# Hashed attention: one pair of heads at a time, maxima in PSUM, one low part per pair

### What is the reference?

```python
q_bits = (np.einsum('bhsd,dk->bhsk', q, proj) > 0)          # 6 bits, k likewise
mask = q_bucket[:, :, :, None] == k_bucket[:, :, None, :]
scores = np.where(mask, scale * np.matmul(q, k.transpose(0, 1, 3, 2)), -1000000000.0)
scores = scores - np.max(scores, axis=-1, keepdims=True)
attn = np.exp(scores)
attn = attn / (np.sum(attn, axis=-1, keepdims=True) + 1e-09)
return np.matmul(attn, v)
```

### What does the change do?

- Hashing moves into the loop: `hash_pair(p)` stands ahead of the loop for pairs 0 and 1, and for pairs 2 to 7 at unit 8 of the loops of heads 1, 3, 5, 7, 9, 11. It uses banks 2 and 3, and alternates between q (partitions 0 to 31) and k (32 to 63). `pair_in` and `bits` have two buffers each.
- The low part of q and of k is formed once per pair over 128 partitions, in the pair's buffer (`query_low(p)`, `key_low(p)`), and DMAs copy it to each head's tile (`load_lower`). The loads of a head are split: `load_words`, `load_upper`, `load_value`, `load_bits` (now two DMAs), `load_lower`.
- Row maxima are written to PSUM, into columns 400 and up of banks 0 and 2. `maxima` writes them into a wide tile of 25 columns a query tile, whose zeros make each 24-column window the masked layout. `turn_maxima` does six transposes instead of one, and the placing is a plain copy by ScalarE after exponential 9; the mask `diag` goes, the constants shrink from 1,047 to 279 columns.
- `value_sum_rows` has two instructions, both out of PSUM, instead of three; the denominators also lie in PSUM.
- The preset of the value tiles covers one column instead of all.

```diff
 
 SCORE_AT = [0, 1, 3, 4, 5, 6]
 VALUE_AT = [3, 4, 6, 7, 9, 10]
-SUM_AT, MAX_AT = 7, 9
+SUM_AT, HASH_AT, MAX_AT, BITS_AT = 7, 8, 9, 3
+HASH_PAIR = 1
+R_COL, DEN_COL = 400, 400
 
 DVE_TILE = 3
 
 T_START, T_COUNT, T_EXPERT = 0, 12, 24
+
+
+def hash_slot(p):
+    return 2 * p - 3
+
+
+def tiles_taken(h, t):
+
+    return T * h + t + 2 + min((h + 1) // 2, PAIRS - 1)
 
...
+        pair_up = [x[:, :, :].bitcast(BF16).rearrange("p k (n two) -> p k n two", two=2)[:, :, :, 1] for x in pair_in]
...
+        max_of = max_wide[:, :].rearrange("p (t a c) -> p t a c", a=2, c=FLAG_ROWS + 1)
+        max_tile = max_wide[:, 0:T * FLAG_ROWS].rearrange("p (t r) -> p t r", r=FLAG_ROWS)
+        turned = bank(T_BANK)[:, 0:SEQ // 2].bitcast(BF16)
+        row_max = psum[:, S_BANK:S_BANK + 4:2, R_COL:R_COL + T // 2].rearrange("p a t -> p t a")
...
-            def load_head(h):
+            def load_words(h):
 
                 b, a = h % BUFS, h % 2
-                rows = qk[h // 2, a * D:(a + 1) * D]
                 if h >= BUFS:
                     sp.wait_ge(u_ready, h - BUFS + 1)
-                sp.dma_start(head[b][0:D, QB:KB + 1, :], rows).then_inc(score_in[b], 16)
-                for side in range(2):
-                    sp.dma_start(head[b][side * D:(side + 1) * D, MA:SA + 1, :], rows).then_inc(parts_in[b], 16)
-                sp.dma_start(value[b][:, :, 0:D], v[h]).then_inc(value_in[b], 16)
+                sp.dma_start(head[b][0:D, QB:KB + 1, :], qk[h // 2, a * D:(a + 1) * D]).then_inc(score_in[b], 16)
+
+            def load_upper(h):
+
+                b, a = h % BUFS, h % 2
+                for side, kind in enumerate((MA, SA)):
+                    sp.dma_start(head[b][side * D:(side + 1) * D, kind, :], qk[h // 2, a * D:(a + 1) * D, side, :])\
+                        .then_inc(parts_in[b], 16)
+
+            def load_lower(h):
+
+                b, a, i = h % BUFS, h % 2, h // 2 % 2
+                sp.wait_ge(q_lo_ready, h // 2 + 1)
+                sp.wait_ge(k_lo_ready, h // 2 + 1)
+                for side, kind in enumerate((SA, MA)):
+                    sp.dma_start(head[b][side * D:(side + 1) * D, kind, :], pair_in[i][a * D:(a + 1) * D, 1 - side, :])\
+                        .then_inc(parts_in[b], 16)
+
+            def load_value(h):
+                sp.dma_start(value[h % BUFS][:, :, 0:D], v[h]).then_inc(value_in[h % BUFS], 16)
 
             def load_bits(h):
 
-                b, n = h % BUFS, h // SET_HEADS
-                row = SET_ROWS * (h // 2 % PAIR_SET) + HASHES * (h % 2)
-                sp.wait_ge(bits_ready, n + 1)
-                sp.dma_start(head[b][BIT_ROW:BIT_ROW + HASHES, QB:KB + 1, :], bits[n][row:row + HASHES, :, :])\
-                    .then_inc(score_in[b], 16)
+                b, i, row = h % BUFS, h // 2 % 2, HASHES * (h % 2)
+                sp.wait_ge(bits_ready, h // 2 + 1)
+                for which, kind in enumerate((QB, KB)):
+                    sp.dma_start(head[b][BIT_ROW:BIT_ROW + HASHES, kind, :],
+                                 bits[i][BAND * which + row:BAND * which + row + HASHES, :]).then_inc(score_in[b], 16)
 
...
+            def load_pair(p):
+                if p >= 2:
+                    for h in (2 * p - 4, 2 * p - 3):
+                        sp.wait_ge(parts_in[h % BUFS], 64 * (h // BUFS + 1))
+                sp.dma_start(pair_in[p % 2][:, :, :], qk[p]).then_inc(pair_loaded[p % 2], 16)
+
+            load_pair(0)
+            sp.wait_ge(zeroed, 1)
+            sp.dma_start(proj2[0:64, 0:BITS], proj).then_inc(proj_in, 16)
+            sp.dma_start(proj2[64:128, HASHES:HASHES + BITS], proj).then_inc(proj_in, 16)
             sp.dma_start(cst[:, :], consts).then_inc(cst_in, 16)
+            load_words(0)
+            load_upper(0)
             sp.wait_ge(heads_zeroed, 2)
-            load_head(0)
-            for i in range(PAIR_SET, PAIRS):
-                load_pair(i)
-            load_head(1)
+            load_value(0)
             load_bits(0)
+            load_lower(0)
+            load_pair(1)
+            load_words(1)
             load_bits(1)
+            load_upper(1)
+            load_lower(1)
+            load_value(1)
+            load_words(2)
+            load_upper(2)
+            load_pair(2)
+            load_bits(2)
+            load_lower(2)
+            load_value(2)
...
-            for h in range(2, NH):
-                load_head(h)
+            for h in range(3, NH):
+                load_words(h)
+                load_upper(h)
+                load_value(h)
                 load_bits(h)
+                load_lower(h)
+                if h % 2 and h // 2 + 2 < PAIRS:
+                    load_pair(h // 2 + 2)
...
-            def hash_set(n):
-                for m in range(PAIR_SET):
-                    i = PAIR_SET * n + m
-                    pe.wait_ge(pair_loaded[i], 16)
+            def hash_pair(p):
+
+                pe.wait_ge(pair_loaded[p % 2], 16 * (p // 2 + 1))
+                if p:
+                    pe.wait_ge(max_ready, 2 * p - 1)
+                for half in range(2):
                     for which in range(2):
-                        for half in range(2):
-                            o = bank(4 * n + 2 * which + half)[SET_ROWS * m:SET_ROWS * (m + 1), 0:HALF]
-                            last = mm(o, proj2[:, :], pair_in[i][:, which, half * HALF:(half + 1) * HALF],
-                                      start=True, stop=True)
+                        o = bank(S_BANK + 2 * HASH_PAIR + half)[BAND * which:BAND * (which + 1), 0:HALF]
+                        last = mm(o, proj2[:, :], pair_in[p % 2][:, which, half * HALF:(half + 1) * HALF],
+                                  start=True, stop=True)
                 last.then_inc(hashed, 1)
...
             def score_tile(h, t):
 
-                b, n = h % BUFS, T * h + t
+                b = h % BUFS
                 if t == 0:
-                    pe.wait_ge(score_in[b], 32 * (h // BUFS + 1))
-                if n >= 2:
-                    pe.wait_ge(s_free, n - 1)
+                    pe.wait_ge(score_in[b], 48 * (h // BUFS + 1))
+                    if h:
+                        pe.wait_ge(max_ready, h)
+                if t == HASH_PAIR:
+                    pe.wait_ge(s_free, 1 if h == 0 else tiles_taken(h, 0) - 1)
+                if t >= 2:
+                    pe.wait_ge(s_free, tiles_taken(h, t - 2))
                 for half in range(2):
                     cols = slice(half * HALF, (half + 1) * HALF)
-                    last = mm(bank(S_BANK + 2 * (n % 2) + half)[:, 0:HALF], head_up[b][0:AUX, QB, t * P:(t + 1) * P],
+                    last = mm(bank(S_BANK + 2 * (t % 2) + half)[:, 0:HALF], head_up[b][0:AUX, QB, t * P:(t + 1) * P],
...
-                    pe.wait_ge(k_lo_ready, h + 1)
-                    pe.wait_ge(q_lo_ready, h + 1)
+                    pe.wait_ge(parts_in[b], 64 * (h // BUFS + 1))
                     pe.wait_ge(max_placed, h + 1)
...
                 pe.wait_ge(max_ready, h + 1)
-                nc.tensor.transpose(bank(T_BANK)[AUX:AUX + FLAG_ROWS, 0:64].bitcast(BF16), max_parts[:, :], ident[:, :])\
-                    .then_inc(max_turned, 1)
+                for t in range(T):
+                    last = nc.tensor.transpose(turned[AUX:AUX + FLAG_ROWS, t * P:(t + 1) * P], max_tile[:, t, :], ident[:, :])
+                last.then_inc(max_turned, 1)
...
-            for n in range(SETS):
-                hash_set(n)
+            hash_pair(0)
             pe.wait_ge(cst_ready, 1)
             for t in range(T):
                 score_tile(0, t)
-
-            pe.wait_ge(bits_ready, SETS)
             turn_maxima(0)
+            hash_pair(1)
...
+                    if h == hash_slot(h // 2 + 2) and h // 2 + 2 < PAIRS and i == HASH_AT:
+                        hash_pair(h // 2 + 2)
...
+            def scale_bits(p):
+
+                act.wait_ge(signs_ready, p + 1)
+                keys = bits[p % 2][BAND:2 * BAND, :]
+                nc.scalar.activation(keys, keys, ACT.Copy, scale=cst[BAND:2 * BAND, C_BIT:C_BIT + 1]).then_inc(bits_ready, 1)
+
+            def place_maxima(h):
+
+                act.wait_ge(max_turned, h + 1)
+                r = slice(AUX, AUX + FLAG_ROWS)
+                copy(head[h % BUFS][r, QB, :], turned[r, :]).then_inc(max_placed, 1)
+
+            act.wait_ge(cst_in, 16)
+            act.wait_ge(heads_zeroed, 2)
+            scale_bits(0)
+            place_maxima(0)
 
             for h in range(NH):
                 for i in range(UNITS):
@@ -775,6 +825,10 @@
                     act.wait_ge(st_ready, n + 1)
                     nc.scalar.activation(probs[h % 2][:, t, half * HALF:(half + 1) * HALF],
                                          bank(ST_BANK + n % 2)[:, 0:HALF], ACT.Exp, scale=SCALE).then_inc(exp_done, 1)
+                    if h % 2 == 0 and h // 2 + 1 < PAIRS and i == BITS_AT:
+                        scale_bits(h // 2 + 1)
+                    if h + 1 < NH and i == MAX_AT:
```

(61 more changed lines are left out.)

102 lines of the change are left out of this document (26 added, 76 removed).

### Where does the old version spend its time?

One profiled execution on the slowest core, in us unless ns is written; L12 is line 12 of the kernel. 1 busy time (PEld: TensorE's weight loads), 2 busy tenths in 40 slices (PEclk: granted clock), 3 DMA queues, 4 the chain that ended last, 5 costly groups with the idle time before them and its releaser, 6 DMA issues.

```text
span 803.5 us, 14593 instructions
## 1 busy us (share of the span) xinstructions
PE 684.7 (85%) x6280; PEld 444.0 (55%) x6290; DVE 412.0 (51%) x641; ACT 279.1 (35%) x464; POOL 419.1 (52%) x238
## 2 busy tenths in 40 slices
PE   4468878778878792399999987799999999999995
PEld 1124555546555692399999987344444444444442
DVE  3188999999999326264555554323232322223231
ACT  0123434434344350067566775241312111121111
POOL 3236666766676695927979899153412211131112
PEclk9768989999999955599999985999999999999998
DMA  9970635446366051637777889100000000010001
GB/s 251 251 123 10 133 74 123 92 94 121 72 131 223 14 198 66 248 112 264 258 254 270 284 274 380 61 1 0 1 1 16 37 1 1 0 53 1 1 0 52
DMA packets 44287, 91.33 MB, mean 114 GB/s; under 512 B 15824, under 2 KB 19920, under 8 KB 44224
## 3 DMA queue, kind: packets, MB, share of 16 engines
q1 hardware_dynamic: 42304, 84.10, 36.3%
q0 software_dynamic: 1920, 6.31, 2.1%
HBM read 83.41 MB, written 6.30 MB: 112 GB/s over the span
## 4 chain that ended last, share of the span: by engine, by line
PE 65%; DVE 18%; DMA 6%; POOL 6%; issue 2%; ACT 2%; SPq 1%; DVEq 0%; ACTq 0%
PE psum L726 8%; PE psum L727 8%; PE psum L728 8%; DVE row_max L906 5%; PE psum L743 4%; PE psum L742 4%; PE psum L744 4%; PE psum L507 4%; POOL low L1187 3%; DVE vsum L932 3%; DVE max_parts L912 3%; DMA head<-bits 2%; PE psum L658 2%; PE psum L660 2%; PE psum L659 2%; PE psum L522 2%
## 5 line engine op out<-in xcount | busy, mean ns | idle before, releaser
L1168 POOL TENSOR_TENSOR probs_lo<-probs 128x768 bf16<-128x768 f32 x80 | 123.5, 1551 | 78.2 <-ACT probs L776 78.1
L1187 POOL TENSOR_TENSOR low<-ring 128x4096 bf16<-128x4096 f32 x20 | 140.1, 7015 | 38.7 <-DMA ring<-in_moe_w 32.1
L1232 POOL TENSOR_TENSOR s_lo<-sv,s_hi 128x512 bf16<-128x512 f32 x36 | 41.6, 1155 | 218.1 <-ACT s_hi L764 218.1
L776 ACT ACTIVATE probs<-psum 128x384 f32<-128x384 f32 x192 | 91.3, 491 | 141.6 <-PE psum L523 141.1
L726 PE MATMUL psum<-y,ring 128*128 128x512 bf16 x288 | 110.1, 382 | 4.1 <-DVE sv L1134 4.1
L1127 DVE TENSOR_TENSOR gp<-psum,inv_at 128x512 f32<-128x512 f32 x36 | 24.9, 692 | 167.2 <-PE psum L728 166.0
L727 PE MATMUL psum<-y,ring 128*128 128x512 bf16 x288 | 110.1, 382 | 0.0
L728 PE MATMUL psum<-y,low 128*128 128x512 bf16 x288 | 110.0, 382 | 0.0
L906 DVE TENSOR_REDUCE row_max<-psum 128x1 f32<-128x768 f32 x96 | 87.6, 952 | 14.3 <-PE psum L507 14.2
L855 ACT ACTIVATE sig<-gp 128x512 f32<-128x512 f32 x36 | 22.7, 629 | 156.9 <-DVE gp L1127 156.9
L522 PE MATMUL psum<-head 128*128 128x384 bf16 x192 | 69.3, 361 | 3.5 <-ACT probs L776 2.5
(11 more groups left out here) (188 smaller groups left out, 1549.2 us busy)
## 6 DMA issues: line engine op xcount, KB each, us to landing
ring<-in_moe_w SPq DMA_DIRECT2D x20, 2048.0 KB, 8.9
head<-in_qk SPq DMA_DIRECT2D x48, 384.0 KB, 6.7
pair_in<-in_qk SPq DMA_DIRECT2D x8, 768.0 KB, 10.9
rows_in<-sorted_x SPq DMA_DIRECT2D x12, 257.0 KB, 4.5
value<-in_v SPq DMA_DIRECT2D x16, 192.0 KB, 7.2
ring<-in_moe_w_gate SPq DMA_DIRECT2D x4, 768.0 KB, 12.2
ring<-in_moe_w_val SPq DMA_DIRECT2D x4, 768.0 KB, 11.9
wo<-in_moe_w_out SPq DMA_DIRECT2D x1, 3072.0 KB, 15.4
```

The source lines that it names most:

```text
L776: nc.scalar.activation(probs[h % 2][:, t, half * HALF:(half + 1) * HALF], bank(ST_BANK + n % 2)[:, 0:HALF], ACT.Exp, scale=SCALE).then_inc ...
L1168: G.tensor_tensor(probs_lo[par][:, t, :], probs[par][:, t, :], probs_up[par][:, t, :], ALU.subtract)\
L1187: G.tensor_tensor(low[k % RING][:, :], ring[k % RING][:, :], upper[k % RING][:, :, 1], ALU.subtract)\
```

### What were the times without the change?

| | us |
|---|---|
| median of three runs | 800.28 (796.48 to 801.71) |
| the profiled execution | 805.44 |
| its span | 803.5 |
| PE / DVE / ACT / POOL busy | 684.7 / 412.0 / 279.1 / 419.1 |

### What happened to the run time?

New time over old: 0.9245, so faster.

| | before | after |
|---|---|---|
| median, us | 799.31 (796.48 to 801.71, 4 runs) | 740.05 (739.46 to 740.22, 4 runs) |
| profiled execution, us | 805.44 | 740.22 |
| its span, us | 803.5 | 738.4 |
| ratio after / before | | 0.9245, 95% interval 0.9204 to 0.9286 |

Forecast were 744.3 and a range of 728 to 768. First the page of the changed kernel: busy time of the engines, TensorE's busy tenths and its granted clock in 40 slices of 18.5 us.

The account below looks back on a forecast made before the run. VectorE, busy in nearly all of a head's 14.12 us, was taken to set the loop. 805.44 - 26.3 (start) - 29.7 (fourteen periods) = 749.4 profiled; the same gain from the median gives 744.3, range 728 to 768.

Parts of the forecast that it names:

- Start to the first block: Before the loops: first score tile at 15.7 us, first transposed block at 26.7 instead of 49.20.
- First block to turning: Loop 0, VectorE's signs, low part, reductions, maxima and sum: 9.0 us where it took 12.78 before.
- The waits at lines 912 and 932: VectorE in the loops queues behind GpSimd; out of PSUM the two lines save 1.0 and 1.05 us a head.
- The period: Steady loop of a head: VectorE 11.6 and TensorE 11.2 us, taken as 12.0 instead of 14.12.
- 1.46 wait at line 964: VectorE in the loop: this line may now meet a GpSimd instruction, 0 to 1.46 us, half taken.
- upper bound: Period of 13.0 us: all of line 964's and the low part's waits, hash at 2.8, half a us of hand-over.
- The hash: TensorE in six loops: matmuls to alternating partition groups overlap, 1.4 us a pair; 2.6 at the start at half clock.
- ScalarE's placing: Steady loop: placing the maxima on ScalarE takes at most 0.98 us, covered by TensorE's other work.
- SP's queue: Loops: 8 transfer issues a head for 5, costed at nothing unless a transfer came later than a period.
- the wait only moves: Loops: VectorE and GpSimd still collide at other lines, period 12.9 to 13.2, about 758 us; chance 0.18.
- The slower rival: Loops: TensorE becomes the bound and its granted clock drops to 1.2 GHz more, 801 to 820 us; chance 0.05.

Follow-up runs that it names:

- e8: Kernel before with only the first four pairs loaded and hashed ahead of the heads, heads 8 to 15 using the bits of heads 0 to 7: 793.11 us.
- e10: Kernel before with GpSimd's low parts cut to a few columns from head 2 on and ScalarE zeroing the keys' low part, VectorE's work untouched: 773.53 us.
- e6: Changed kernel with a pair's hash matmuls reordered, the query's two halves first and then the key's: 740.32 us.
- e4: Changed kernel with the maxima placed by VectorE, between signs and the query's low part, instead of by ScalarE: 742.58 us.
- e3: Kernel before with one part alone, row maxima in PSUM and the value sum's rows computed out of PSUM by two instructions: 834.34 us.
- e5: e3 with the query's low part formed for the next head after a loop's third reduction instead of at the loop's end: 772.94 us.

### Why was the prediction right?

The sum was 805.44 - 26.3 - 29.7 = 749.4; the profiled execution took 740.22. The missing 9.2 are 1.6 at the start, 2.7 in the periods, and 4.8 behind them, for which the forecast had nothing (0.1 lies outside the span). From median to median it is 744.3 forecast and 740.05 measured: 56.0 us of gain were forecast, 59.3 came.

- **Start to the first block.** 26.7 forecast, 25.98 measured. First tile at 15.7 forecast, 15.40 measured, with an issue at 11.7 and 12.16 and a transfer of 4 and 3.24. The reason given, that far less data is ahead of the bits, fits e8, whose transfer is 7.1 us longer with the DMA engines full.
- **First block to turning.** 9.0 forecast, 8.12 measured.
- **The waits at lines 912 and 932.** Right in their cause, and shown by e10. In size, quieting GpSimd alone gives 26.8 of the 32.4 us that the loops gained. The sum left out line 911, which waited too: 0.55 us before, 0.18 after.
- **The period.** 12.0 forecast, 11.80 measured, but by a different composition. Half of the 1.46 wait at line 964 was to stay on VectorE: L1013 takes 993 ns, so it did not come. It came at L957 instead, 1.25 us once a pair, which the forecast had only in its upper bound. VectorE was to be the slower with 11.6, reckoned from the whole period of 14.12 as if VectorE had been busy in all of it; it was busy 185.11 of 198 us, 13.2 a period, and is now busy 138.17 of 170, 9.6 a period. In fact TensorE sets a plain loop (10.75, forecast 10.6 without hash), and is busy 164.96 of 170 us from 34 to 204. The rest of the 11.80 are six pairs' 1.55 us for the hash and 0.75 us in the loop behind it. That 12.0 came so near is luck in part: the step that made VectorE the bound was wrong.
- **The hash.** 1.4 us a pair forecast and 1.49 measured, 2.6 and 2.77 at the start. The reason, twins of different partition groups with 0.32 us a pass at full clock and 0.64 at half, is what the rows show: two passes start together, 486 ns each, where the pair at 32.38 had one at a time. e6 changed nothing because its order keeps both groups in a pair.
- **ScalarE's placing.** 0.98 or less forecast, 803 ns measured, hidden; on VectorE it would cost 0.27 us in some loops only (e4).
- **SP's queue.** Costed at nothing; no wait of TensorE on a transfer shows from 34 to 204 us.
- **The rival "the wait only moves".** It had 0.18 and didn't decide, but e3 shows that it was the most real danger: with the low part left once per head at the end of the loop, the PSUM part alone loses 33 us (834.34 for 801.67). The change escapes it, it seems, through the part that looked least important, the low part once per pair, which begins at the turning (118.80 for 118.63) where e3's begins 1.5 us behind it. No run puts the once-a-head low part back into the changed kernel, so this is argued and not shown. The forecast had bounded that collision at one GpSimd instruction, 1.46; e3 puts the bound at three.
- **The clock.** The slower rival needed it to fall; with TensorE waiting less it rose, from 0.93 (62 to 260 us) to 1.00 (34 to 204 us). The rival counted one "8" in the loop of before; the earlier trace rows has two.
- **The last 4.8 us.** 1.3 are the last head's. The other 3.5 lie in the experts, which no edit touched, and so they are no part of what the change is worth. From the last turning to the end of the span the changed kernel takes 539.1 and the one before 543.9, but e3 539.1, e8 540.3 and e5 544.1, all with the stages of before: it is scatter between executions, not the change.

### What carries over to other kernels?

A short VectorE instruction that takes five or ten times its normal duration is waiting for something; look at what GpSimd began just before it. Taking such a wait away moves everything behind it, so look up in both engines' rows what the next instruction with two SBUF inputs will meet, and look for a place where it meets the least of GpSimd: here one instruction's place was worth 61 us, more than the change as a whole. When a price is read from a matmul's row, look at the duration of a single record, which here tells the clock (486 or 847 ns), and at the distance between starts, which tells whether two run together. And when an experiment changes nothing, look whether it took away what it was meant to take away.
